# A fused attention, experts and product kernel: first loads and constants in another order, and weight sums one set later in the last layers

## The edit

At the start: the load of `s` goes from SyncE's queue to the head of ScalarE's; the first pair's transposes of full tiles no longer wait for the 64-row tails, which get a semaphore of their own; the clearing of `zero_rows` goes from VectorE to GpSimd; two warm-up matmuls fewer; `maskt` and `tail_ident` are made after the first pair's low parts of `q` and `k`; the first bias is spread in two halves of 256 columns, both heads in one bank, through banks 2 and 5 instead of one head each in banks 2 and 3. In the first group of the last layers: GpSimd makes the weight sums of units 2 and 3 after sets 1 and 2 instead of after sets 0 and 1; ScalarE's high parts of unit 2 come in set 2 instead of set 3; VectorE's first low part of unit 2 closes set 2, and only its second is left in set 3.

```diff
-WARM_UP = 11
+WARM_UP = 9
+    FIRST_BIAS = [S_BANK[2], R_BANK[1]]
...
-    AB_LOW_FIRST = {3: [(2, 0), (2, 1)], 4: [(3, 0)], 5: [(3, 1)]}
+    AB_LOW_FIRST = {3: [(2, 1)], 4: [(3, 0)], 5: [(3, 1)]}
...  SyncE
-        sp.dma_start(s_rows[:, :], sf).then_inc(s_loaded, DMA)
-        load_nat(0, qf, 0, q_loaded)
+        for r in range(2):
+            sp.dma_start(nat[0][:, 0, 0:FULL, r, :],
+                         qf[r, 0:MAIN, :].rearrange("(t p) d -> p t d", p=PART)).then_inc(q_loaded[0], DMA)
+        sp.dma_start(nat[0][0:TAIL, 0, FULL, :, :],
+                     qf[0:2, MAIN:S, :].rearrange("r p d -> p r d")).then_inc(first_tails, DMA)
...  GpSimd
+        pool.memset(zero_rows[:, :], 0.0).then_inc(rows_set, 1)
...
-                if n < 2:
-                    mix_ab(g, 2 + n)
+                if n in ((1, 2) if g == 0 else (0, 1)):
+                    mix_ab(g, 2 + n - (1 if g == 0 else 0))
...  ScalarE
+        act.dma_start(s_rows[:, :], sf).then_inc(s_loaded, DMA)
...
-            for r in range(2):
-                act.wait_ge(first_bias_mm, r + 1)
-                copy(bias[0][:, r, :], S_BANK[2 + r][:, :], first_bias)
+            for half in range(2):
+                act.wait_ge(first_bias_mm, half + 1)
+                copy(bias[0][:, :, half * SPLIT:(half + 1) * SPLIT],
+                     FIRST_BIAS[half][:, :].rearrange("p (r s) -> p r s", r=2), first_bias)
...
-                for unit, at in ((2, 3 if g == 0 else 2), (3, 4)):
+                for unit, at in ((2, 2), (3, 4)):
...  VectorE
-        dve.memset(zero_rows[:, :], 0.0)
...
+        dve.wait_ge(rows_set, 1)
         after(dve.tensor_tensor_scan(s_rows[:, :], s_pos[:, :], zero_rows[:, :], 0.0, ALU.add, ALU.add))
...
             if p == 0:
-                dve.wait_ge(first_bias, r + 1)
+                dve.wait_ge(first_bias, 1 if t < 2 else 2)
...
+            if k == -1:
+                tail_constants()
...
-                for unit, part in lows[0:1]:
+                for unit, part in lows:
                     low_w1(UNITS + GC * g + unit, unit % 2, part)
                 if j > 0:
                     add_c11(i, n, s)
                     add_u4(i, n, s)
-                for unit, part in lows[1:2]:
-                    low_w1(UNITS + GC * g + unit, unit % 2, part)
-                if j > 0:
                     add_c10(i, n, s)
...
                 add_c01(i, n, s)
+                if g == 0 and n == 2:
+                    low_w1(UNITS + 2, 0, 0)
                 low_ab(j, n, m, s, 0)
...  TensorE
-                pe.wait_ge((q_loaded, k_loaded)[i][z], 3 * DMA * (p // 2 + 1))
+                pe.wait_ge((q_loaded, k_loaded)[i][z], DMA * (3 * (p // 2 + 1) - (1 if z == 0 else 0)))
...
+                if p == 0:
+                    pe.wait_ge(first_tails, 2 * DMA)
...
-                    pe.wait_ge(first_bias, 2)
+                    pe.wait_ge(first_bias, 1)
...
-            for r in range(2):
-                pe.matmul(S_BANK[2 + r][:, :], ident[0:HEADS, r:r + 1].broadcast_to([HEADS, PART]),
-                          cum_rows[:, 0:MAIN], start=True, stop=True).then_inc(first_bias_mm, 1)
+            for half in range(2):
+                for r in range(2):
+                    ins = pe.matmul(FIRST_BIAS[half][:, r * SPLIT:(r + 1) * SPLIT],
+                                    ident[0:HEADS, r:r + 1].broadcast_to([HEADS, PART]),
+                                    cum_rows[:, half * SPLIT:(half + 1) * SPLIT], start=True, stop=True)
+                ins.then_inc(first_bias_mm, 1)
```

More of the change, by code:

```diff
@@ L221, in attention_experts_product @@
     k_loaded = [sem(f"k_loaded{z}") for z in range(2)]
+    first_tails = sem("first_tails")
     v_loaded = [sem(f"v_loaded{z}") for z in range(2)]
@@ L230, in attention_experts_product @@
     half_set = sem("half_set")
+    rows_set = sem("rows_set")
     table_loaded = sem("table_loaded")
@@ L852, in _ @@
         act.dma_start(nat[0][0:TAIL, 1, FULL, :, :],
-                      kf[0:2, MAIN:S, :].rearrange("r p d -> p r d")).then_inc(k_loaded[0], DMA)
+                      kf[0:2, MAIN:S, :].rearrange("r p d -> p r d")).then_inc(first_tails, DMA)
         act.wait_ge(const_set, 1)
@@ L1133, in _, with tail_constants @@
         dve.tensor_scalar(maskb[:, :], ramp[:, :], place_of[:, 0:1], MASKED, ALU.is_gt, ALU.mult).then_inc(const_set, 1)
-        dve.wait_ge(const_set, 3)
-        for r in range(2):
-            rows = slice(r * D, (r + 1) * D)
-            dve.tensor_copy(maskt[rows, :], maskb[rows, r * TAIL:(r + 1) * TAIL]).then_inc(const_set, 1)
-        dve.tensor_tensor(tail_ident[:, :], ident[:, 0:TAIL], ident[:, TAIL:PART], ALU.add).then_inc(const_set, 1)
+        def tail_constants():
+            dve.wait_ge(const_set, 3)
+            for r in range(2):
+                rows = slice(r * D, (r + 1) * D)
+                dve.tensor_copy(maskt[rows, :], maskb[rows, r * TAIL:(r + 1) * TAIL]).then_inc(const_set, 1)
+            dve.tensor_tensor(tail_ident[:, :], ident[:, 0:TAIL], ident[:, TAIL:PART], ALU.add).then_inc(const_set, 1)
         def low_qk(p, i):
```

## The computation

```python
# q, k, v: [2, 8, 576, 64]; s: [2, 8, 576]
cum = cumsum(maximum(s, 0), -1)
scores = q @ k.T / 8 + minimum(-(cum_i - cum_j), 0), causal   # softmax, @ v
x = attention output as [1152, 512]
P = exp(x @ w_gate); 8 Sinkhorn rounds on P                    # [1152, 8]
x2 = sum_e P[:, e] * (relu(x @ w1[e]) @ w2[e])                 # w1[e] [512, 1024]
out = ((x2 @ w_a) * (x2 @ w_b)) @ w_out                        # w_a, w_b [512, 1536]
```

## The kernel as it stood

| | |
|---|---|
| median of 3 runs | 1083.09 us (1083.08 to 1084.53) |
| profiled execution, its own time | 1083.52 us |
| its span in the trace | 1081.7 us |
| TensorE matmul (PE) busy | 1072.5 us, 99% |
| VectorE (DVE) busy | 704.7 us, 65% |
| ScalarE (ACT) busy | 425.4 us, 39% |
| GpSimd (POOL) busy | 334.2 us, 31% |
| chain that ended last | PE 95%, DVE 1%, SPq 1%, POOL 1%, issue 1% |

### Its profile

One profiled execution on the slowest core, in us unless ns is written; L12 is line 12 of the kernel. 1 busy time (PEld: TensorE's weight loads), 2 busy tenths in 40 slices (PEclk: granted clock), 3 DMA queues, 4 the chain that ended last, 5 costly groups with the idle time before them and its releaser, 6 DMA issues.

```text
span 1081.7 us, 19242 instructions
## 1 busy us (share of the span) xinstructions
PE 1072.5 (99%) x6746; PEld 966.4 (89%) x6746; DVE 704.7 (65%) x1498; ACT 425.4 (39%) x984; POOL 334.2 (31%) x440
## 2 busy tenths in 40 slices
PE   8999999999999999999999999999999999999999
PEld 6777989889898998989899898989989899898997
DVE  7778966666565665647566564756657687486682
ACT  6888637233251523416142341514324433132230
POOL 1445604122140412314042240413214275144420
PEclk9999999999999999999999999999999999999999
DMA  8762211111111111111111111110211102102002
GB/s 185 200 136 71 59 40 40 59 35 45 59 39 39 39 58 39 47 50 39 39 39 58 39 58 39 39 45 33 59 53 45 38 3 79 40 21 76 23 1 88
DMA packets 91702, 59.27 MB, mean 55 GB/s; under 512 B 32736, under 2 KB 78048, under 8 KB 91648
## 3 DMA queue, kind: packets, MB, share of 16 engines
q1 hardware_dynamic: 90448, 58.27, 19.2%
q10 hardware_dynamic: 1200, 0.30, 0.1%
HBM read 56.15 MB, written 2.40 MB: 54 GB/s over the span
## 4 chain that ended last, share of the span: by engine, by line
PE 95%; DVE 1%; SPq 1%; POOL 1%; issue 1%; DMA 0%; ACT 0%; DVEq 0%; POOLq 0%
PE bank L1767 15%; PE bank L1769 14%; PE bank L1768 14%; PE bank L1892 14%; PE bank L1893 14%; PE bank L1894 14%; PE bank L1752 2%; PE bank L1715 2%; PE bank L1646 1%; DVE kept_c L1253 1%; SPq L503 0%; PE bank L1604 0%; PE bank L1686 0%; DMA nat<-in_k 0%; PE bank L1789 0%
## 5 line engine op out<-in xcount | busy, mean ns | idle before, releaser
L694 POOL TENSOR_TENSOR hl<-kept_c,hh 128x320 fp32r<-128x320 f32 (+1 forms) x128 | 104.9, 820 | 525.0 <-ACT kept_c L892 525.0
L1892 PE MATMUL bank<-w2h,hh 128*128 128x512 f32 x680 | 266.2, 392 | 0.0
L1893 PE MATMUL bank<-w2l,hh 128*128 128x512 f32 x680 | 264.8, 389 | 0.0
L1894 PE MATMUL bank<-w2h,hl 128*128 128x512 f32 x680 | 264.8, 389 | 0.0
L1419 DVE SCALAR_TENSOR_TENSOR acc<-bank,P,acc 128x512 f32<-128x512 f32 x135 | 101.4, 751 | 196.0 <-PE bank L1894 196.0
L1767 PE MATMUL bank<-xh,w1h 128*128 128x320 f32 (+1 forms) x704 | 209.7, 298 | 0.4 <-DVE kept_c L1253 0.3
L1253 DVE TENSOR_TENSOR kept_c<-bank,kept_c 128x256 f32<-128x256 f32 (+1 forms) x440 | 183.9, 453 | 38.3 <-PE bank L1769 34.9
L1769 PE MATMUL bank<-xh,w1l 128*128 128x320 f32 (+1 forms) x704 | 208.3, 296 | 0.0
L1768 PE MATMUL bank<-xl,w1h 128*128 128x320 f32 (+1 forms) x704 | 208.3, 296 | 0.0
L890 ACT ACTIVATE hh<-kept_c 128x256 fp32r<-128x256 f32 (+1 forms) x256 | 113.3, 443 | 155.7 <-DVE kept_c L1253 155.7
L791 ACT ACTIVATE kept_one<-bank 128x256 f32<-128x256 f32 (+1 forms) x88 | 34.8, 396 | 322.6 <-PE bank L1769 322.5
(11 more groups left out here) (155 smaller groups left out, 1412.8 us busy)
## 6 DMA issues: line engine op xcount, KB each, us to landing
raw<-in_moe_w SPq DMA_DIRECT2D x32, 512.0 KB, 3.6
raw<-in_moe_w SPq DMA_DIRECT2D x32, 256.0 KB, 2.7
raw<-in_moe_w SPq DMA_DIRECT2D x64, 128.0 KB, 2.7
bias<-cum_dram SPq DMA_DIRECT2D x14, 256.0 KB, 3.5
raw<-in_moe_w_a SPq DMA_DIRECT2D x12, 256.0 KB, 2.9
raw<-in_moe_w_b SPq DMA_DIRECT2D x24, 128.0 KB, 2.9
raw<-in_moe_w_out SPq DMA_DIRECT2D x6, 512.0 KB, 3.7
bias_tail<-cum_dram SPq DMA_DIRECT2D x16, 144.0 KB, 4.3
```

What stands on the lines that cost most here:

```text
L694: pool.tensor_tensor(hl[:, 3 - place, columns(b, s)], src[:, 0:width(s)], hh[:, place, columns(b, s)].bitcast(F32), ALU.subtract).then_inc ...
L1892: pe.matmul(bank, hh[:, place, at], w2h[:, place, :], start=(nth == 0), stop=False)
L1893: pe.matmul(bank, hh[:, place, at], w2l[:, place, :], start=False, stop=False)
L1894: ins = pe.matmul(bank, hl[:, 3 - place, at], w2h[:, place, :], start=False, stop=(nth == 3))
```

## Forecast, written ahead of the run

The prediction took TensorE, busy 99% of the span, to bound the kernel, so only its waits could give: 2.2 us (last layers) + 0.6 us (start) = 2.8 us off 1083.09, or 1080.3 us, between 1079.2 and 1081.8.

## Measured

About level: a run takes 0.25% less time than it did.

The changed kernel takes 1081.70 us (median of 10, 1080.64 to 1082.25) against 1084.26 us (median of 10, 1082.95 to 1085.98) measured beside it. The ratio is 0.9975, 95% interval 0.9966 to 0.9984: 2.6 us or 0.25% faster. The three runs of the kernel before that were known when the prediction was made are among its ten. The profiled execution took 1081.88 us.

The account below looks back on a forecast made before the run.

Parts of the forecast that it names:

- The 1.9 us term: First group of the last layers: with GpSimd's weight sums one set later, TensorE's whole 1.9 us wait on kept_one should leave.
- The 0.6 us term: End of set 3, last layers' first group: moving one VectorE low part to set 2 should remove most of 0.6 us.
- The start, 0.6 us: Kernel start: q loads go about 0.45 us earlier, two fewer warm-ups let TensorE take them; 0.6 us gained.
- this limit: At the start: the next loads keep TensorE from using more than the queue gives, about 0.45 us earlier.
- The feared other side: Last layers: ScalarE's high part of unit 2 holds up the next kept_one; with k later at the start, about 1083.8 us.

## Afterwards

### Why the prediction was right, and where it was not

The prediction was 1080.3 us against 1083.09, a gain of 2.8 us; measured were 1081.70 us against 1084.26, a gain of 2.6 us. The time itself is 1.4 us above the forecast, near the upper end of its range of 1079.2 to 1081.8 us, because the kernel before, too, took 1.2 us more than in the three runs that the forecast started from. The gain came out near the forecast partly by luck: the last layers gave what was forecast, the start did not. In what follows a fall is a stretch in which TensorE's clock goes from 2.4 to 1.2 GHz while it works; most executions of the kernel before have one or two, and its 18 executions without any have a median of 1083.40 us.

The main cause is one order on GpSimd. In the first group of the last layers it made the weight sums of unit 2 before it multiplied the results of set 1; ScalarE's split waited for that product, the copy that frees TensorE's bank stood behind the split, and TensorE stood still for 1.9 us. With the sums one set later the wait is gone. That edit alone, on the kernel before, gives 1081.42 us, and 1081.05 us in the executions with no fall, 2.35 us under the 1083.40 us of the kernel before in the same condition; all edits of the last layers give 1080.97 us, 2.43 us under it.

**The 1.9 us term: right, and somewhat small.** Instruction by instruction, TensorE gains 2.1 us at that point; the weight loads, which run ahead of the matmuls, had stood still for 2.19 us before it.

**The 0.6 us term: wrong.** The prediction took this wait at VectorE for a matter of two low parts of the weights in one set, and expected most of it to leave with one of them moved. The changed kernel still has a wait of 0.63 us for a sum of VectorE, on an earlier product of the next set. With the remaining part moved behind two sums it was 0.4 us on a later product, and the time didn't change (1080.68 against 1080.67 and 1080.81 us with no fall). With no fall on either side the last layers gave 2.4 us, where 2.2 were predicted, mostly because the first term was larger (2.1 to 2.2 us of the 2.4), not because the second came true.

**The start, 0.6 us: the mechanism was there, and most of the gain was not.** The prediction let the first q loads go 0.45 us earlier, and all behind them in the queue. The first transposes do start 1.0 us earlier, at 5.30 instead of 6.27 us, but with only the start changed the kernel took 1084.32 us against 1084.29. With no fall on either side the start's edits are worth about 0.2 us (1080.78 us for the changed kernel, median of 7, against 1080.97 with the last layers' edits alone, median of 6). Two things take the gain away. First, the lead can be spent at the load of the third pair's k. It is issued by SyncE at 14.20 us, 0.19 us earlier than before and not the 0.45 us that the prediction gave the whole queue, and in one execution a lead of 1.09 us shrank to 0.29 us at a wait of 0.80 us for it. In two others it landed sooner and leads of 0.83 and 0.71 us passed it whole, so this takes the gain in some executions, not in all. The prediction did name this limit, and set it too wide.

Second, and not in the prediction at all, the two warm-up matmuls that were taken out guard TensorE's clock. Counted over the kernels without the 1.9 us wait, 25 of 36 executions with nine had a fall and 11 of 55 with eleven (for the changed kernel alone 12 of 19 and 4 of 13); in all five of their profiles that have one it lies near the start. One such fall costs 1.15 us in the changed kernel (1081.93 against 1080.78 us, medians of 11 and 7 executions). In the profiles the falls come where the clock rose late: in four of the five with a fall at the start it rose only behind the last warm-up, and in no profile without one. Taking two warm-ups out of a kernel with the old start and the new last layers moved its median from 1081.01 to 1082.69 us, measured on two chips on which the kernel before took 1084.29 and 1084.16 us. The prediction counted the two warm-ups as a part of the start's gain; with no fall the changed kernel took 1080.78 us with nine and with eleven (medians of 7 and 9), so taking them out brought nothing.

**The two errors hid each other.** The kernel before has a fall in 42 of 60 executions. Its 1.9 us wait is a cause of some of them: on one chip 17 of 20 executions with the wait had a fall, and 4 of 15 with the same start and the wait taken away; and with the wait left in and only the start changed, the clock went to half behind that wait, at 882 us, and cost 0.8 us. So taking the wait away is worth more in the median than the wait: the last layers' edits alone bring 3.3 us (1081.01 against 1084.29), the start's edits put 0.7 to 0.8 us back on top of them (1081.70 and 1081.80), and 2.6 us are left. With no fall on either side it is 2.6 us too, 2.4 from the last layers and 0.2 from the start. The predicted 2.8 us, 2.2 and 0.6, is near that by the sum more than by its terms.

The feared other side, ScalarE's high part of unit 2 ahead of its split of set 2 holding up the next `kept_one`, didn't come. It ran from 883.31 to 885.10 us, the split followed at 885.01 and `kept_one` at 885.37, and TensorE has no wait on that copy.

The changed kernel with eleven warm-ups has the lower median, 1080.83 us (of 13) against 1081.80 us (of 19) with nine. Most of that is the median stepping over from executions with a fall to those without. The means are only 0.2 us apart, 1081.29 and 1081.50 us, within their scatter, because the four falls with eleven cost more, 1.7 us each (1082.47 against 1080.78 us). The best medians were 1080.68 and 1080.76 us, each of 5 executions with no fall, from that kernel with the late low part and with s back on SyncE's queue; both are within 0.1 us of its 1080.78 us with no fall.

What stays open: where in the kernel before its falls lie, since its one profile has none; why a late rise of the clock is followed by a fall, and why fewer warm-ups make that more frequent; which of the start's other edits (the tails' own semaphore, the clearing on GpSimd, the later constants, the bias in halves) earns the 0.2 us, since none of them was taken alone; and whether some activity behind the warm-ups could end the falls at the start. Three idle matmuls behind the bias didn't (2 of 11) and cost 0.6 us.

### What to carry to other kernels

An in-order engine that looks idle (GpSimd at 31%) can still set the end: look for long operations with slack that stand ahead of a short one that someone waits for, and swap them. A lead won at the start lasts only as far as the next load that wasn't moved with it, so follow it, instruction by instruction, to the place where it vanishes, and in more than one execution. Take no warm-up matmuls out on the evidence of one profile: list the granted clock of many executions, and compare executions with the same number of falls before a difference of a microsecond is given to a cause. Look at the mean beside the median: where about half of the executions have a fall, the median jumps by the whole price of one.

### What the runs showed of the hardware

TensorE's clock fell to half with little idleness about it. In the changed kernel's profiled execution TensorE was busy for all of 7 to 10 us, with the 16-row bias matmuls in it for 1.99 us, and the granted clock was 0.50 from 10 to 13 us. The Trainium skill, "TensorE: Matmul & The Clock Gate", section "What's actually happening", puts the lower state after an idle window; these rows don't show one, and at 882 us the longest wait before the fall was 1.9 us. The same section says that the window is free-running and doesn't start anew with a kernel; that fits profiles whose programs are alike up to there and whose clock rises at different times: twenty-two records of warm-ups took 4.10 us in one and 5.06 us in another. What followed differed as well: of two executions of the changed kernel one had its full clock from 10 to 13 us (28 matmuls) and one half of it (18 matmuls).

Up to 4 us the profile's granted clock reads 1.00, but the warm-ups don't run at one pace: 18 records of them (two for each) were busy for 3.76 us in one execution and 4.21 us in another of the same kernel, and 22 for 4.10 us in the kernel before. They start 213 ns apart at first and 111 ns apart later. The reading there isn't to be trusted; the pace of the matmuls is.

A small store became slow among loads: 36 KB took 2.1 us from issue to landing when issued at 6.50 us, and 3.7 us when issued at 5.64 us behind the same loads, 0.3 MB of them on a second queue. So the one issued sooner landed later, at 9.3 instead of 8.6 us. The Trainium skill, "DMA: Bandwidth & Descriptors", section "Issuing engines are not separate DMA queues", says that transfers of all issuing engines interleave on the same DMA engines. That fits the slower store, though no run here changed the queue alone.
